# Weight loads, a halved store and weight sums moved around the last batch's v projection

### Which function is being tuned?

```python
scores = where(masks, (q @ k.T) / sqrt(64), -1e9)      # 8 heads; 4 local, 4 strided
x = softmax(scores) @ v                                # (4, 576, 512)
# gated block
h = gelu_tanh(x @ w_in)                                # 512 -> 1024
u, v = h[..., :512], h[..., 512:]
v_n = (v - mean(v)) / sqrt(var(v) + 1e-6) * g_ln
v_s = einsum('ts,bsd->btd', w_sg, v_n) + b_sg          # mixes the 576 tokens
x = x + (u * v_s) @ w_out
# feed-forward block
xn = (x - mean(x)) / sqrt(var(x) + 1e-6) * g_ln2
out = x + relu(xn @ w_ch1) @ w_ch2                     # 512 -> 2048 -> 512
```

### Which lines change?

The raw weights of units 0 and 1 are issued once the last attention scores are done (their memory lies where the queries were). The store of batch 2 is issued in two halves of the tokens, each when its four out groups are added, and the first half has a semaphore of its own, which the first `centre` waits for. The rest parts of the two units come between the halves, the first parts behind both. On GpSimd the weight sums wait until VectorE has done the channel sums of both halves (acc_step).

```diff
@@ -320,6 +320,7 @@
         gh_ready, gl_ready = sem("gh_ready"), sem("gl_ready")
         res_done = sem("res_done")
         x_saved = [sem(f"x_saved{b}") for b in range(B)]
+        x_first = sem("x_first")
         xr_in = [sem(f"xr_in{i}") for i in range(4)]
         wff_in = [sem("wff_in0"), sem("wff_in1")]
         f_in = [sem(f"f_in{u}") for u in range(UNITS)]
@@ -654,9 +655,16 @@
                 sp.wait_ge(res_done, (b + 1) * NOUT + 1)
                 sp.dma_start(x_dram[b], res[:, b * KC * S:(b + 1) * KC * S]).then_inc(x_saved[b], 16)
 
+            def save_half(b, h):
+                sp.wait_ge(res_done, b * NOUT + (h + 1) * KC + 1)
+                sp.dma_start(x_dram[b].rearrange("p (c t) -> p c t", c=KC)[:, :, h * HALF:(h + 1) * HALF],
+                             half_at(b, h)).then_inc(x_saved[b] if h else x_first, 16)
+
             def load_raw(g):
                 if g >= 2:
                     sp.wait_ge(w_sum, NSUMS * (g - 1))
+                else:
+                    sp.wait_ge(scores_ready, B * TWINS)
                 sp.dma_start(w_raw[:, g % 2, :], w_ff[g]).then_inc(wff_in[g % 2], 16)
 
             def load_first(g):
@@ -704,6 +712,8 @@
 
             def load_x(n, i):
                 sp.wait_ge(x_saved[n], 16)
+                if n == B - 2:
+                    sp.wait_ge(x_first, 16)
                 if n == 0:
                     sp.wait_ge(xn_done, 2 * B)
                 else:
@@ -726,12 +736,15 @@
                 if b >= 2:
                     save_x(b - 2)
                 load_qkv(b)
-            sp.wait_ge(pv_ready, B * TWINS)
-            save_x(B - 2)
             for g in range(2):
                 load_raw(g)
+            save_half(B - 2, 0)
+            sp.wait_ge(pv_ready, B * TWINS)
+            for g in range(2):
+                load_rest(g)
+            save_half(B - 2, 1)
+            for g in range(2):
                 load_first(g)
-                load_rest(g)
             for g in range(2, EARLY):
                 load_raw(g)
                 load_first(g)
@@ -925,6 +938,7 @@
 
             def last_period(b):
                 spread_rstd(1)
+                pool.wait_ge(acc_step, 3 * (4 * (b - 1) + 2))
                 for g in range(2):
                     sum_weights(g)
                 split_all_v(b)
@@ -1353,7 +1367,7 @@
             def centre(n, h):
                 x = half_at(n, h)
                 mean = statistic_at(4 * n + h).unsqueeze(1).broadcast_to([P, KC, HALF])
-                dve.wait_ge(x_saved[n], 16)
+                dve.wait_ge(x_first if n == B - 2 and h == 0 else x_saved[n], 16)
                 dve.wait_ge(stat_ready, 4 * n + h + 1)
                 dve.tensor_tensor(x, x, mean, ALU.subtract).then_inc(xc_done, 1)
 
```

### What does the profiler show before the change?

The page is one execution under the profiler, slowest core; times in us unless marked ns, Lnnn a source line. Parts: engine busy times, 40 slices in busy tenths (PEclk is TensorE's granted clock), DMA queues, the critical chain, the costliest instruction groups (busy, mean ns, idle before and its releaser), DMA issues.

```text
span 688.2 us, 14199 instructions
## 1 busy us (share of the span) xinstructions
PE 663.7 (96%) x5158; PEld 627.1 (91%) x5160; DVE 548.8 (80%) x1305; ACT 354.0 (51%) x894; POOL 253.5 (37%) x261
## 2 busy tenths in 40 slices
PE   7799999999999999899999999999989999999997
PEld 4569888999889988899999999999989999999997
DVE  5867995899679966997876785697989599796993
ACT  5765683488347854244554363345574354344440
POOL 0459331624252346558435356333001414112121
PEclk9999999999999999899999999999999999999999
DMA  8651005200440015108443667869851724526301
GB/s 287 249 176 59 2 1 200 104 1 2 135 187 1 2 36 191 55 24 285 146 155 109 198 231 250 305 193 344 294 174 34 288 91 172 209 70 247 133 18 51
DMA packets 49012, 98.26 MB, mean 143 GB/s; under 512 B 4656, under 2 KB 32176, under 8 KB 46256
## 3 DMA queue, kind: packets, MB, share of 16 engines
q1 hardware_dynamic: 48240, 96.16, 40.1%
q0 software_dynamic: 704, 1.21, 0.7%
HBM read 64.83 MB, written 32.52 MB: 141 GB/s over the span
## 4 chain that ended last, share of the span: by engine, by line
PE 64%; issue 15%; DVE 8%; POOL 7%; DMA 3%; ACT 2%; SPq 1%; DVEq 0%; POOLq 0%; ACTq 0%
PE pair L1840 11%; PE pair L1842 11%; PE pair L1841 11%; PE pair L1631 7%; PE pair L1633 7%; PE pair L1632 7%; PE pair L1688 3%; PE pair L1670 3%; PE pair L1655 2%; DVE stage L1504 2%; POOL xr L986 1%; POOL vn_lo L839 1%; DMA w_raw<-w_ff_dram 1%; POOL res L538 1%; POOL rstd_v L834 1%
## 5 line engine op out<-in xcount | busy, mean ns | idle before, releaser
L1840 PE MATMUL pair<-xf_hi,w_hi 128*128 128x288 f32 x896 | 266.9, 298 | 5.4 <-DVE w_lo L518 2.7
L1841 PE MATMUL pair<-xf_lo,w_hi 128*128 128x288 f32 x896 | 265.3, 296 | 0.0
L1842 PE MATMUL pair<-xf_hi,w_lo 128*128 128x288 f32 x896 | 264.4, 295 | 0.0
L1840 PEld LDWEIGHTS pair<-xf_hi,w_hi 128*128 128x128 f32 x896 | 168.7, 188 | 7.6 <-issue 4.2
L1842 PEld LDWEIGHTS pair<-xf_hi,w_lo 128*128 128x128 f32 x896 | 169.4, 189 | 0.0
L1841 PEld LDWEIGHTS pair<-xf_lo,w_hi 128*128 128x128 f32 x896 | 168.9, 188 | 0.0
L1100 ACT ACTIVATE xf_hi<-res 128x576 fp32r<-128x576 f32 x140 | 93.2, 681 | 98.5 <-PE pair L1842 55.2
L1504 DVE TENSOR_TENSOR stage<-pair,stage 128x576 f32<-128x576 f32 x136 | 100.8, 753 | 43.0 <-PE pair L1842 37.4
L565 DVE TENSOR_TENSOR xf_lo<-res,xf_hi 128x576 fp32r<-128x576 f32 x140 | 109.3, 799 | 3.4 <-ACT xf_hi L1100 3.4
L986 POOL TENSOR_TENSOR xr<-xr,stage 128x576 f32<-128x576 f32 x16 | 36.3, 2266 | 163.5 <-DVE stage L1504 163.3
L1188 ACT ACTIVATE stage<-stage 128x576 f32<-128x576 f32 x64 | 43.5, 683 | 88.5 <-DVE stage L1504 88.4
(11 more groups left out here) (133 smaller groups left out, 1297.6 us busy)
## 6 DMA issues: line engine op xcount, KB each, us to landing
hid_scratch<-stage SPq DMA_DIRECT2D x64, 288.0 KB, 3.2
res<-hid_scratch SPq DMA_DIRECT2D x16, 1152.0 KB, 6.5
w_raw<-w_ff_dram SPq DMA_DIRECT2D x16, 512.0 KB, 4.2
v_sb<-vW_dram SPq DMA_DIRECT2D x16, 384.0 KB, 7.1
x_scratch<-res SPq DMA_DIRECT2D x4, 1152.0 KB, 5.3
xr<-x_scratch SPq DMA_DIRECT2D x16, 288.0 KB, 2.9
out_dram<-xr SPq DMA_DIRECT2D x16, 288.0 KB, 2.3
k_sb<-kT_dram SPq DMA_DIRECT2D x15, 304.0 KB, 7.0
```

Of the source, the lines that this page charges most:

```text
L1840: pe.matmul(dst, wh, xh, start=(start and x == 0), stop=False)
L1841: pe.matmul(dst, wh, xl, start=False, stop=False)
L1842: last = pe.matmul(dst, wl, xh, start=False, stop=(stop and x == n - 1))
```

### How long did it take before?

| | |
|---|---|
| time, median of 3 | 688.06 us |
| profiled execution's own time | 690.06 us |
| its span in the trace | 688.2 us |
| granted clock, mean | 0.989 |
| PE busy | 663.7 us (96%) |
| DVE busy | 548.8 us (80%) |
| ACT busy | 354.0 us (51%) |
| POOL busy | 253.5 us (37%) |

### What was expected?

TensorE was taken to bound the stretch except for one wait in the last batch. Wait 3.0 plus slow clock 2.9, less 0.7 of new waits, gives 5.2 us: 688.1 - 5.2 = 682.9 us, between 681.2 and 686.2.

### Faster or slower?

The kernel now needs 0.68% less time.

The changed kernel takes 683.30 us (median of 7 runs, 682.26 to 685.81), the kernel before 688.06 us. The ratio of their times is 0.9932, with a 95% interval of 0.9916 to 0.9948: 4.7 us less, 3.6 to 5.8. The prediction was 682.9 us.

A forecast was written before the change was run, and what follows sets the result against it.

The forecast's parts named there:

- The sums start when the channel sums are done and take 7.4 us.: GpSimd, last batch: the eight weight sums start near 259.8 after VectorE's second channel sum, take 7.4 us, end near 267.2.
- The first variance comes 3.7 us earlier.: GpSimd's queue, last batch: the sums end 3.7 us earlier, with the first statistic there near 267 to take up.
- The wait of 2.99 us disappears: TensorE before the mix groups: last vn_lo ends near 281.1, ahead of the u groups' end at 281.9; saves 3.0 us.
- The slow clock disappears with it and gives 2.9 us.: TensorE from 285 to 295, behind the idle stretch: granted clock of 0.50 and 0.92 expected to vanish, saving 2.9 us.
- VectorE, nearly full, gives back 0.7 us.: Gated stretch: VectorE's first gate moves only about 3 us, TensorE 5.9; 0.7 us of new waits allowed.
- The sum of 5.2 us: Whole kernel: total gain forecast, 5.9 us from wait and slow clock less 0.7 us of new waits.
- With the store halved, the first weight parts land and are split in time.: Loads and splits ahead of the v statistics: first weight parts land and are split before 266, first statistic near 267.
- The strongest way to the other side: the sums collide with VectorE's centring and splits.: GpSimd against VectorE: statistics come no earlier, wait and slow clock return a little later, 689 us; no separate chance given.

### Why was the prediction right?

The main cause of the gain: in the last batch TensorE waited 2.99 us for the last vn_lo, the low part of the normalised v that GpSimd makes, because eight weight sums stood ahead of the norms in GpSimd's queue and could not begin until their raw weights had landed. With the loads early, the sums begin 3.6 us sooner behind the add of batch 2's last out group, and the wait is gone: TensorE is busy for 5.00 of 5 us in every window from 255 to 320. With only the raw loads put back behind the store the kernel took 686.8 us, with a wait of 1.91 us; with only the sums held back to the second centring 689.4 us, with a wait of 4.01 us. The early raw loads and GpSimd's wait for the channel sums, without the rest of the change, gave the whole gain: a ratio of 0.9933 to the kernel before, against 0.9932.

Point by point:

- *The sums start when the channel sums are done and take 7.4 us.* Right: 4.9 us behind the last out group's add, and 7.4 us long.
- *The first variance comes 3.7 us earlier.* It came 3.1 us earlier, since it then waited 0.53 us for VectorE's statistic, which the prediction had expected as early as the end of the sums. That was barely enough: the last vn_lo was there about 0.2 us before TensorE could use it.
- *The wait of 2.99 us disappears.* Right, all of it.
- *The slow clock disappears with it and gives 2.9 us.* The clock did stay at 1.00, but the size was off in two ways. The 2.9 us are lost clock and not lost time: from the first mix product to the last out group's add the stage took 30.5 us in the trace before and 28.2 us after, 2.3 us less. And they were taken from one execution: in the trace of another kernel with this stage unchanged and a wait of 2.89 us the clock lost 1.7 us and the stage 1.2 us. Keeping TensorE busy in the wait with 22 surplus matmuls, which held the clock at 1.00, saved 0.6 us (2.0 saved to 0.8 lost); with 30 of them in the wait of 4.0 us the saving was 0.9 us. What is left of the 4.7 us gain behind a wait of 3.0 us is 1.7 us. So the term is some 1 to 1.7 us in the medians, an estimate from these figures.
- *VectorE, nearly full, gives back 0.7 us.* It gave back nothing. Its first gate came 3.3 us earlier, as expected, and no new wait of TensorE is seen up to 320. The stretch from the first mix product to the last add took 28.2 us in the changed kernel and just as long in the kernel before with the wait filled by matmuls, in which TensorE started the mix groups no earlier than before.
- The sum of 5.2 us came within 0.5 us of the 4.7 measured partly by luck: the clock term was 1.2 to 1.9 us too large, and the 0.7 us taken off for VectorE, which did not come, made up for part of it.
- *With the store halved, the first weight parts land and are split in time.* They did, though some 0.7 us later than the 266 us forecast (the split ends at 264.9, which is 266.7 when the times of both traces are counted from the same add), and the halving was without worth: with the store whole again the kernel took 683.7 us, a ratio of 0.9928 against 0.9932. The first centring then waits 0.56 us for the store, but the second one waits for TensorE either way. The early raw loads and GpSimd's wait alone, all else as before, gave 0.9933.
- *The strongest way to the other side: the sums collide with VectorE's centring and splits.* The collision is real, but its costly place is the channel sums, which the prediction did not name, and what prevents it there is the one line that makes GpSimd wait. Without that line the kernel took 685.6 us: two channel sums took 1.71 us instead of 1.02, and TensorE waited 1.1 us for them inside the v projection. Some 1.5 of the 4.7 us hang on it. With the splits the sums do collide in the changed kernel: VectorE's two splits of the first weight parts take 2.31 us there, and 1.29 us in the kernel with the raw loads alone, whose sums are over by then. The statistic that GpSimd waits 0.53 us for comes right behind them, so this collision probably makes that wait; it used up slack and brought no wait of TensorE. The centrings took 1.35 us each before and after.

Why the fallen clock costs less in the medians than in single traces is settled in part. The record has the mean granted clock of every execution. It was 0.9917 in 27 executions of the kernel before and 0.9945 in 11 with the wait filled by matmuls, a difference of 1.9 us of lost clock and not 2.9; and in the two traces with a fallen clock behind a wait of 2.99 or 2.89 us, 2.3 of 2.9 us and 1.2 of 1.7 us of lost clock came out as time. Together these make about 1.4 us, an estimate that the interval of the filled wait allows (up to 2.0 saved). That the median gained only 0.6 us stays open. The traces show two more waits near 500 and 515 us with a fallen clock behind one or the other, and which one differs from trace to trace; no run took these falls away one by one, so what they add is not shown.

### What carries over to other kernels?

When TensorE waits at the end of a stage, follow the wait back to the queue of the engine that releases it, and ask what stands ahead there and what that waits for: here a transfer that held up work which was not urgent by 3.6 us. Starting that work as early as possible is not best either; where it has two inputs in SBUF and runs on GpSimd, try it behind the operations of VectorE that TensorE waits for, which was worth some 1.5 us here. Take the cost of a fallen clock from several traces, not from one, and from the length of the stage rather than from the lost clock.

### What was not expected of the hardware?

A wait of 1.91 us was enough for the granted clock to fall, to 0.80 and 0.86 in the two windows, while in the kernel before a wait of 2.99 us led to 0.50 and 0.92 and in another kernel 2.89 us to 0.66 and 1.00. The depth of the fall does not follow the length of the wait from one trace to the next. The Trainium skill (TensorE: Matmul & The Clock Gate, section "What's actually happening") says that there are only two levels, 1.2 and 2.4 GHz; a window's 0.50 is the lower one throughout and 0.66 a mix of both, with which these rows agree.

Of two engines that contend, VectorE lost more where its channel sums of 128x288 met GpSimd's weight sums of 128x256: they grew from 0.46 to between 0.80 and 0.84 us, by up to 83%, and the weight sums from 0.74 to 0.84 us, by 14%. Where the weight sums met VectorE's splits of 128x512, both lost much: the splits grew from 0.69 us to 1.16 and 1.22 us, two of the sums from 0.74 to 1.07 us.
